# One-hot rows of the first head: products with an identity in place of transfers, and another order in SyncE's queue

### What does this kernel compute?

```python
q_assign = np.argmax(np.einsum('bhsd,hcd->bhsc', q_n, c_n), axis=-1)
k_assign = np.argmax(np.einsum('bhsd,hcd->bhsc', k_n, c_n), axis=-1)
mask = q_assign[:, :, :, None] == k_assign[:, :, None, :]
scores = scale * np.matmul(q, k.transpose(0, 1, 3, 2))
scores = np.where(mask, scores, -1000000000.0)
scores = scores - np.max(scores, axis=-1, keepdims=True)
attn = np.exp(scores)
attn = attn / (np.sum(attn, axis=-1, keepdims=True) + 1e-09)
x = np.matmul(attn, v)
...
```

### Which lines change?

For the first head alone, TensorE multiplies windows of the one-hot tile with an identity, so that its columns come out on partitions 64 to 79 in PSUM banks 2 to 5; VectorE copies the query rows and ScalarE the key rows from there into `q1` and `k1`. The one-hot tile gets 64 more columns ahead of it (`hot_all`, with a copy of the identity), so that each window can be 80 columns wide. The second head keeps its eight transfers, but SyncE issues its four behind `place_second` and `place_last`. VectorE no longer turns the first head's rows, and 6 fillers stand where there were 17.

```diff
             sq = [sb_early(f"sq{i}", [P, G_TOK]) for i in range(2)]
-            cl_t, cl_d, cl_s, cl_w, hot = (sb_early(n, [P, 2, JT, C2]) for n in ("cl_t", "cl_d", "cl_s", "cl_w", "hot"))
+            cl_t, cl_d, cl_s, cl_w = (sb_early(n, [P, 2, JT, C2]) for n in ("cl_t", "cl_d", "cl_s", "cl_w"))
+            hot_all = sb_early("hot_all", [P, D + 2 * JT * C2], F32R)
             rows_t = sb_early("rows_t", [P, 2, TG])
+        hot = hot_all[:, D:].rearrange("p (h j c) -> p h j c", h=2, j=JT)
         p_all = [arena[:, S * i:S * i + S] for i in range(NP_)]
...
             "t1_hi", "t1_lo", "t2_hi", "t2_lo", "t3_hi"))
-        cl_end = sb("cl_end", [P, 2 * JT * C2 * 6 - 4 * G_TOK])
+        cl_end = sb("cl_end", [P, 2 * JT * C2 * 6 + D - 4 * G_TOK])
...
         placed_first, still_set = sems("placed_first", 2), sem("still_set")
-        F_TURNED, F_BELOW, F_BELOW_FIRST, F_ROWS = (1, 4), (3, 9), (7, 13), (10, 14)
+        F_TURNED, F_BELOW, F_BELOW_FIRST, F_ROWS = (1, 4), (3, 9), (7, 12), 13
+        first_picked, first_copied = sem("first_picked"), sem("first_copied")
         F_SIGN, F_HOT = (1, 4), (3, 6)
...
+        def picked(bank):
+            return psum[D:D + NCL, bank, 0:HALF].rearrange("c (j g t) -> c j g t", j=JT // 2, g=NG)
+        def first_rows_of(t, half):
+            return t[0][D:D + NCL, 0, :].rearrange("c (g j t) -> c j g t", g=NG, j=JT)[
+                :, JT // 2 * half:JT // 2 * half + JT // 2]
         def later(j):
...
-        N_CONST, N_CONST_DVE = 7, 3
+        N_CONST, N_CONST_DVE = 7, 4
         block = ctx.enter_context(nc.Block())
...
                 sp.dma_start(k1[0][0:D, 0].bitcast(F32), k2[0][D:P, 0].bitcast(F32)).then_inc(placed_first[0], DMA)
-                for i in range(2):
-                    sp.wait_ge(first_dve, F_ROWS[i])
-                    for g in range(NG):
-                        sp.dma_start(q1[0][D:D + NCL, i, TG * g:TG * g + TG].bitcast(F32),
-                                     rows_t[32 * g:32 * g + NCL, i]).then_inc(placed_first[i], DMA)
+            def place_second_head():
+                sp.wait_ge(first_dve, F_ROWS)
+                for g in range(NG):
+                    sp.dma_start(q1[0][D:D + NCL, 1, TG * g:TG * g + TG].bitcast(F32),
+                                 rows_t[32 * g:32 * g + NCL, 1]).then_inc(placed_first[1], DMA)
...
                     place_second(G)
+                    if G == 0:
+                        place_last(0)
+                        place_second_head()
                 if h == BH - 2:
...
                     place_x(h - 1)
-                if h % 2 == 0 and 0 <= G < NPAIR:
+                if h % 2 == 0 and 0 < G < NPAIR:
                     place_last(G)
...
-            def place_key_rows(i):
-                act.wait_ge(first_dve, F_ROWS[i])
+            def place_key_rows():
+                act.wait_ge(first_dve, F_ROWS)
                 for g in range(NG):
-                    act.dma_start(k1[0][D:D + NCL, i, TG * g:TG * g + TG].bitcast(F32),
-                                  rows_t[32 * g + NCL:32 * g + 2 * NCL, i]).then_inc(placed_first[i], DMA)
+                    act.dma_start(k1[0][D:D + NCL, 1, TG * g:TG * g + TG].bitcast(F32),
+                                  rows_t[32 * g + NCL:32 * g + 2 * NCL, 1]).then_inc(placed_first[1], DMA)
...
             first_sign(1)
-            place_key_rows(0)
+            act.wait_ge(first_picked, 2)
+            for half in range(2):
+                s.activation(first_rows_of(k1, half), picked(4 + half), ACT.Copy).then_inc(first_copied, 1)
             round_heads(0, 3)
             first_hot(1)
             round_heads(0, 4)
             act.wait_ge(rounded, 5)
             act.dma_start(k1[0][0:D, 1].bitcast(F32), k2[0][D:P, 1].bitcast(F32)).then_inc(placed_first[1], DMA)
             round_heads(0, 5)
-            place_key_rows(1)
+            place_key_rows()
...
             d.tensor_copy(ident_r[:], ident[:]).then_inc(const_dve, 1)
+            d.tensor_copy(hot_all[:, 0:D], ident[:, 0:D]).then_inc(const_dve, 1)
...
                 if G == 1:
-                    for i in range(2):
-                        dve.wait_ge(placed_first[i], N_P1)
+                    dve.wait_ge(placed_first[1], N_P1)
                 else:
                     dve.wait_ge(placed1[(G - 1) % 2], placed1_by(G - 1))
-                d.transpose(rows_t[:].rearrange("p h t -> p (h t)"), flat4(hot)).then_inc(cl_dve, 1)
+                d.transpose(rows_t[:].rearrange("p h t -> p (h t)"), hot_all[:, D:].bitcast(F32)).then_inc(cl_dve, 1)
...
-            def first_rows(i):
-                dve.wait_ge(first_act, F_HOT[i])
-                d.transpose(rows_t[:, i], hot[:, i].rearrange("p j c -> p (j c)")).then_inc(first_dve, 1)
+            def first_rows():
+                dve.wait_ge(first_act, F_HOT[1])
+                d.transpose(rows_t[:, 1], hot_all[:, D + JT * C2:].bitcast(F32)).then_inc(first_dve, 1)
...
             first_below(1)
-            first_rows(0)
             first_ranked(1)
+            dve.wait_ge(first_picked, 1)
+            for half in range(2):
+                d.tensor_copy(first_rows_of(q1, half), picked(2 + half)).then_inc(first_copied, 1)
             cluster_max(1)
-            first_rows(1)
+            first_rows()
...
                     if G == 0:
-                        pe.wait_ge(placed_first[i], N_P1)
+                        if i == 0:
+                            pe.wait_ge(placed_first[0], DMA)
+                            pe.wait_ge(first_copied, 4)
+                        else:
+                            pe.wait_ge(placed_first[1], N_P1)
                         pe.wait_ge(rounded, 6 if i else 3)
...
+            def pick_first_rows():
+                pe.wait_ge(first_act, F_HOT[0])
+                for bank, c in ((2, 0), (4, NCL)):
+                    for j in range(JT):
+                        at = C2 * j + c
+                        last = t.matmul(psum[0:D + NCL, bank + j // 3, P * (j % 3):P * (j % 3) + P],
+                                        hot_all[:, at:at + D + NCL], ident_r[:], start=True, stop=True)
+                    last.then_inc(first_picked, 1)
             def cluster(G):
...
                     if h == -2:
-                        for n in range(17):
+                        pick_first_rows()
+                        for n in range(6):
                             keep_running(G_TOK)
```

### What did one profiled run look like?

The page is one execution under the profiler, slowest core; times in us unless marked ns, Lnnn a source line. Parts: engine busy times, 40 slices in busy tenths (PEclk is TensorE's granted clock), DMA queues, the critical chain, the costliest instruction groups (busy, mean ns, idle before and its releaser), DMA issues. The chain is left out here.

```text
span 772.9 us, 10945 instructions
## 1 busy us (share of the span) xinstructions
PE 756.5 (98%) x3677; PEld 584.5 (76%) x3677; DVE 586.1 (76%) x918; ACT 382.5 (49%) x628; POOL 206.1 (27%) x151
## 2 busy tenths in 40 slices
PE   6899999999999999999999999999999999999998
PEld 4666666665657888888888888888888878888886
DVE  6587768776768554567888999999888898888644
ACT  5566766677574222344444443332356463353543
POOL 4589999999970100200000000000000000000000
PEclk9999999999999999999999999999999999999999
DMA  4434434442404323133223222121224112201242
GB/s 154 116 99 117 118 99 129 118 114 62 144 17 151 115 81 109 55 109 102 88 82 109 69 82 82 41 82 53 71 83 123 54 53 72 82 27 42 96 149 96
DMA packets 35921, 70.48 MB, mean 91 GB/s; under 512 B 6120, under 2 KB 10216, under 8 KB 35872
## 3 DMA queue, kind: packets, MB, share of 16 engines
q1 hardware_dynamic: 35248, 69.05, 28.8%
q10 hardware_dynamic: 624, 0.82, 0.3%
HBM read 52.50 MB, written 3.15 MB: 72 GB/s over the span
## 5 line engine op out<-in xcount | busy, mean ns | idle before, releaser
L1060 DVE TENSOR_REDUCE m_half<-psum 128x1 f32<-128x384 f32 x192 | 104.4, 557 | 51.7 <-PE psum L1616 51.0
L581 POOL TENSOR_TENSOR arena<-arena 128x768 f32<-128x768 f32 x75 | 137.3, 1831 | 19.9 <-ACT arena L660 15.8
L660 ACT ACTIVATE arena<-psum 128x384 f32<-128x384 f32 x192 | 87.6, 486 | 58.8 <-PE psum L1593 56.6
L1616 PE MATMUL psum<-k,q 80*128 80x384 f32 x192 | 72.2, 377 | 3.6 <-DMA k<-k 2.5
L1626 PE MATMUL psum<-arena,vv 128*64 128x384 f32 x384 | 72.6, 499 | 0.0
L1590 PE MATMUL psum<-q,k 81*128 81x384 f32 x192 | 66.0, 344 | 0.5 <-DMA q<-q 0.5
L1593 PE MATMUL psum<-q,k 128*128 128x384 f32 x192 | 65.1, 339 | 0.1
L1616 PEld LDWEIGHTS psum<-k,q 80*128 80x128 f32 x192 | 35.9, 187 | 36.3 <-issue 22.9
L1346 DVE TENSOR_TENSOR spare<-spare,psum 128x512 f32<-128x512 f32 (+1 forms) x63 | 51.1, 811 | 10.7 <-PE psum L1788 10.0
L1285 DVE TENSOR_TENSOR k<-raw_all,q 128x512 fp32r<-128x512 f32 x56 | 38.6, 689 | 25.7 <-ACT q L833 25.6
L833 ACT ACTIVATE q<-raw_all 128x512 fp32r<-128x512 f32 x56 | 35.1, 626 | 35.8 <-PE psum L1813 19.3
(11 more groups left out here) (276 smaller groups left out, 1860.5 us busy)
## 6 DMA issues: line engine op xcount, KB each, us to landing
raw_all<-w_dram SPq DMA_DIRECT2D x120, 256.0 KB, 2.7
raw_all<-qk_dram SPq DMA_DIRECT2D x8, 768.0 KB, 4.7
raw_all<-w_dram SPq DMA_DIRECT2D x12, 512.0 KB, 3.6
spare<-w_dram SPq DMA_DIRECT2D x20, 256.0 KB, 3.2
vv<-v_dram SPq DMA_DIRECT2D x8, 384.0 KB, 3.4
q<-lo SPq DMA_DIRECT2D x8, 384.0 KB
x_t<-misc SPq DMA_DIRECT2D x32, 96.0 KB, 2.2
k<-lo SPq DMA_DIRECT2D x8, 378.0 KB
```

Of the source, the lines that this page charges most:

```text
L581: g.tensor_tensor(acc[h % 2][:], first[:], p_of(h, i)[:], ALU.add).then_inc(added, 1)
L660: s.activation(p_of(h, kt)[:, HALF * e:HALF * e + HALF], psum[:, n % NS, 0:HALF], ACT.Exp, scale=SCALE).then_inc(exped, 1)
L1060: d.tensor_reduce(m_half[:, w // 2, w % 2:w % 2 + 1], ps_max[w % NM], AX.X, ALU.max).then_inc(max_taken, 1)
L1616: t.matmul(ps_max[w % NM], q1[p][0:KM, i, P * j:P * j + P], k1[p][0:KM, i, HALF * f:HALF * f + HALF], start=True, stop=True).then_inc(max_ ...
```

### How long did it take before?

| | |
|---|---|
| median of 3 runs (lowest, highest) | 774.75 us (773.98, 774.95) |
| the profiled execution's own time | 774.53 us |
| its span in the trace | 772.9 us |
| TensorE busy, whole span | 756.5 us (98%) |
| TensorE busy, 5.0 to 15.5 us | 9.06 of 10.5 us |
| TensorE busy, 15.5 to 24.5 us | 8.94 of 9.0 us |
| TensorE busy, 24.5 to 37.6 us | 11.24 of 13.1 us |
| TensorE busy, 60 to 200 and 200 to 400 us | 138.24 of 140 and 199.59 of 200 us |
| VectorE, ScalarE, GpSimd busy | 76%, 49%, 27% |
| granted TensorE clock, every stretch | 1.00 |

### What was predicted before the run?

The prediction took a serial start, head 0's row maxima and then its scores, to set the end. A gain of 0.7 us for the maxima and 1.0 us at the first scores, kept nearly whole, gave 773.8 us, range 772.6 to 775.0.

### Did it help?

The edit hardly moved the run time (+0.29%).

The changed kernel takes 776.53 us (median of 22 executions, 773.93 to 779.72) against 774.56 us before (22 executions beside it). The ratio is 1.0029, 95% interval 1.0018 to 1.0040: slower by some 2 us. The executions of the changed kernel spread by 5.8 us, those of the kernel before by 3.9 us. The profiled execution is one of the long ones (778.93 us, span 777.0 us).

The account below looks back on a forecast made before the run.

Parts of the forecast that it names:

- the 1.0 us of gain: At the first scores: start moves from 25.69 us to 24.5 to 25.0, a gain of 1.0 us, called likeliest.
- Operands ready near 13.6 us, maxima held by VectorE's turning of the second head's rows, gain 0.7 us.: Head 0's maxima: operands ready near 13.6 instead of 15.52 us, VectorE's read held by turning; only ScalarE's gain counts, 0.7 us.
- ScalarE's wait and copies: ScalarE's start: waiting for products to about 12.4 us, then 1.0 us of copies, replace 3.01 us issuing transfers; rounding near 13.6.
- The twelve products, put at 1.2 us: TensorE's start: twelve small products after the hot rows exist at 11.1 us take about 1.2 us, an own estimate.
- 12.4 and 1.0 us: Before ScalarE's rounding: the wait for the products ends about 12.4 us, and copies take 1.0 us; rounding starts near 13.6.
- The wait moves to the rows of head 1, the second head, which land near 24, so the first scores start at 24.5 to 25.0, a gain of 1.0 us.: Before first scores: scores' data there near 23.3 us, head 1's rows, four transfers later, near 24; gain 1.0 us.
- What is won before the first scores reaches the end nearly whole.: From first scores to end: TensorE over 99% busy from 60 to 400 us, so each microsecond won early arrives nearly whole.
- Slower if TensorE's clock drops after the idle time between the first maxima and VectorE's first read, 776.5 us.: Head 0's maxima: fillers fall 17 to 6, TensorE idles over 1 us, clock may drop; about 776.5 us; slower: 0.10.

### Why was the prediction wrong?

It forecast 773.8 us in a range of 772.6 to 775.0; the time is 776.53, slower by 0.29% (0.18 to 0.40). The main cause is two losses that the sum did not have, each larger than the 1.0 us of gain that it had. One lies at the end of the program: a 16 KB transfer of instructions that before ran 2.8 us ahead of the last stores now falls into them, and their last landing takes 4.1 to 4.3 us in place of 2.5. Four products of 8 columns, which only make TensorE's program longer, moved it out and took the time from a ratio of 1.0029 (1.0027 in a second measurement) to 1.0004, about 1.8 us; 1.6 to 1.8 us also where only executions of like clock are compared. The other lies in the new order of SyncE's queue, in which the second head's rows are issued last: put into the kernel before without the products, it cost 0.30% (0.13 to 0.46), 2.3 us. Against both stands the gain of products and copies. With the rows put back ahead, three fillers in the idle time before the first scores and the instructions out of the stores, the kernel was 0.22% (0.09 to 0.35) faster than before, 1.7 us. The three together, 1.8 + 2.3 - 1.7 = 2.4 us, come near the 2.0 us measured. That is an estimate: each term is uncertain by about 1 us, and the last has the fillers in it, so that what the products and copies gain alone is not shown. A regular 0.2 us lies outside the traced span: time less span is 1.8 to 2.0 us on average in every kernel with the products, and 1.6 in the kernel before and in the one with the order alone. Its cause is open.

Step by step:

- *Operands ready near 13.6 us, maxima held by VectorE's turning of the second head's rows, gain 0.7 us.* The mechanism was right: the maxima start at 13.63 and VectorE reads at 14.94. The gain is 1.23 us; ScalarE's wait and copies end at 13.09, not 13.6. The twelve products, put at 1.2 us without a row of the trace, take 1.08 us, and a copy of 16 partitions takes ScalarE 0.43 us, not 0.5. The rest is addition: 12.4 and 1.0 us make 13.4.
- *The wait moves to the rows of head 1, the second head, which land near 24, so the first scores start at 24.5 to 25.0, a gain of 1.0 us.* This step failed. The rows were the last to arrive, as said, but at 25.4 us, and the scores start at 25.85. The forecast let the rows land some 0.7 us behind the scores' data, without a row for it, and put TensorE's wait for them at next to nothing. In the kernel before, four such transfers took 2.59 us to issue; behind 762 KB in the same queue they take 4.58 us, the first alone 1.77, and TensorE waits 2.19 us. With the rows issued ahead of that bulk they took 2.63 us and the scores started at 24.61.
- *What is won before the first scores reaches the end nearly whole.* This step failed too. With the second head's rows issued first again, VectorE's reductions ran 1.0 us earlier than before at 60 us, so that what was won before the first scores had been kept, and the last products started 1.74 us earlier; but the span shrank by 0.2 us only, as the last store's landing took 4.1 us in place of 2.5. That landing was a term the forecast did not have. The further 0.7 us on the way came in small steps near 115, 190 and 745 us. The changed kernel shows such steps as well (3.2 us behind at 60 us, 2.4 at the last products); their cause is open, and differences under 1 us between single profiles say little. A reading that stops at the busiest engine's last instruction misses this.
- *Slower if TensorE's clock drops after the idle time between the first maxima and VectorE's first read, 776.5 us.* The time is near by luck: the place is wrong, and about half of the loss is no matter of the clock. That idle time was 0.59 us and the clock stayed at 1.00 for ten microseconds more. It fell after the 2.19 us spent waiting for the second head's rows. Ten fillers, products whose result nobody reads, in that wait kept it at 1.00 and gave back 0.21%. In the changed kernel lengthened by four small products, six executions of twelve have a mean clock of 0.996 or less and a median of 775.7 us, the other six 773.95 us, so a fall costs about 1.7 us where it comes. The kernel before is not free of it either: 22 of 79 of its executions, in three measurements, had 0.996 or less.

The new order was taken for a gain because the second operands' side was followed with care, and the rows, now behind them, were given too little time. The page "DMA: Bandwidth & Descriptors" of the Trainium skill has descriptors taken in ring order on each DMA engine (Queues, rings and completion order). By that, small transfers behind large ones wait for them. The trace agrees in part: one of the four took 4.0 us from issue to landing, where none took more than 2.7 before; but the last of them is late by its issue, which ended at 24.17 us, and why the issue takes longer behind the large ones is open.

### What carries over to other kernels?

When two groups of transfers in one queue change places, follow both to the product that waits for them: here four transfers of 12 KB cost 2.6 us of issue ahead of 762 KB and 3.7 to 4.8 us behind it, and TensorE, left idle by them, lost half its clock on top. Read the end of the program in both traces, not only the last product: compare how long the last stores take to land, and what else shares the DMA engines. Where two kernels differ by 0.2% with identical work at the end, lengthen the program by a few tiny instructions as a control before giving the difference to the change.

### What did the runs show of the hardware?

- The profile counts transfers of instructions on the same 16 DMA engines as data, and where they fall moved with small edits of TensorE's program. The last packet of 16 KB took 0.94 to 1.88 us. In all five profiles with that packet behind the first packet of the last stores (1.8 to 1.9 us behind), the transfers of the stores took 4.5 to 4.9 us; in the six others it began 2.8 to 8.3 us ahead, and they took 3.0 us. The page "Runtime: NRT & Kernel Launch" of the Trainium skill says that an engine's instruction memory is refilled in blocks of 16 KiB, 256 instructions, by DMA queues of their own (Instruction fetch mechanics); the packet's size agrees. Ten more products of 512 columns left it in place, and four moved it, whether of 512 or of 8 columns. Which instruction sets its place was not tested, nor how one packet on one queue can hold up the stores by more than its own time.
- The same sixteen products with the clusters, a little after 10 us, took 0.86 to 0.89 us in seven profiles, 1.14 in one and 1.51 in three, though the profile's clock reads 1.00 in all. With 1.51 us the one-hot products begin at 11.80 in place of 11.10 us, and VectorE reads its first maximum at 15.7 to 15.9 in place of 14.94. The three are the kernels with ten fillers in the long wait and with three fillers before the first scores (twice), so their starts were late by 0.8 to 1.0 us for this reason. Before, the transfers landing at 15.5 us came later than the products would have, and hid this.
- With four fillers of 512 columns in the idle time of 0.6 us behind the second block of maxima, the four late row transfers took 3.69 and 3.70 us to issue in two profiles, and the first scores started at 24.93 and 25.04 us; in five other profiles with the new order they took 4.44 to 4.75 us. SyncE's program is that of the changed kernel. This stays open.
